# Two plain pieces per network, first outputs taken by ScalarE, and another order of the seven products

**Profiler page.** The page is one execution under the profiler, slowest core; times in us unless marked ns, Lnnn a source line. Parts: engine busy times, 40 slices in busy tenths (PEclk is TensorE's granted clock), DMA queues, the critical chain, the costliest instruction groups (busy, mean ns, idle before and its releaser), DMA issues.

```text
span 1447.3 us, 20933 instructions
## 1 busy us (share of the span) xinstructions
PE 1375.2 (95%) x7198; PEld 1244.4 (86%) x7198; DVE 887.8 (61%) x1676; ACT 493.8 (34%) x1002; POOL 427.4 (30%) x305
## 2 busy tenths in 40 slices
PE   5999599999999999999999999999999986999998
PEld 5998488899888999888999888999888975888887
DVE  8775876455655555655555655555555577666665
ACT  4772222433322223322223322223322343443332
POOL 5242422222343222243222243222242202223320
PEclk9999799999999999999999999999999998999999
DMA  7330000000011000011000011000011000001102
GB/s 233 104 101 31 30 29 30 30 30 29 30 44 43 29 29 29 29 43 43 29 29 29 29 43 43 29 29 29 29 43 43 29 1 29 30 30 34 40 15 88
DMA packets 23441, 60.41 MB, mean 42 GB/s; under 512 B 2656, under 2 KB 9824, under 8 KB 22368
## 3 DMA queue, kind: packets, MB, share of 16 engines
q1 hardware_dynamic: 23392, 59.80, 12.6%
HBM read 56.64 MB, written 3.15 MB: 41 GB/s over the span
## 4 chain that ended last, share of the span: by engine, by line
PE 89%; DVE 7%; ACT 2%; issue 1%; DMA 0%; ACTq 0%; DVEq 0%
PE bank L1311 15%; PE bank L1310 15%; PE bank L1312 15%; PE bank L1255 13%; PE bank L1258 13%; PE bank L1257 12%; PE bank L1155 2%; PE bank L1140 1%; DVE acc L1004 1%; ACT hid_hi L546 1%; PE bank L1121 1%; PE bank L1116 0%; PE bank L1117 0%; PE bank L1118 0%; DVE acc L1008 0%
## 5 line engine op out<-in xcount | busy, mean ns | idle before, releaser
L1310 PE MATMUL bank<-w_hi,hid_hi 128*128 128x512 f32 x960 | 376.7, 392 | 14.5 <-DVE acc L978 10.8
L1311 PE MATMUL bank<-w_lo,hid_hi 128*128 128x512 f32 x960 | 376.3, 392 | 0.0
L1312 PE MATMUL bank<-w_hi,hid_lo 128*128 128x512 f32 x960 | 376.3, 392 | 0.0
L390 POOL TENSOR_TENSOR w_lo<-raw_up,w_hi 128x1024 fp32r<-128x1024 f32 x40 | 97.5, 2437 | 916.7 <-ACT w_hi L420 916.7
L987 DVE SCALAR_TENSOR_TENSOR acc<-bank,prob,acc 128x512 f32<-128x512 f32 x348 | 255.8, 749 | 145.7 <-PE bank L1312 145.7
L1255 PE MATMUL bank<-xT_hi,w_hi 128*128 128x384 f32 x672 | 229.7, 342 | 21.1 <-DVE pair_sum L936 18.0
L1258 PE MATMUL bank<-xT_hi,w_lo 128*128 128x384 f32 x672 | 227.3, 338 | 0.0
L1310 PEld LDWEIGHTS bank<-w_hi,hid_hi 128*128 128x128 f32 x960 | 181.9, 189 | 52.7 <-DVE acc L978 11.2
L1257 PE MATMUL bank<-xT_lo,w_hi 128*128 128x384 f32 x672 | 226.6, 337 | 0.5 <-issue 0.5
L1312 PEld LDWEIGHTS bank<-w_hi,hid_lo 128*128 128x128 f32 x960 | 181.5, 189 | 38.2
L1311 PEld LDWEIGHTS bank<-w_lo,hid_hi 128*128 128x128 f32 x960 | 181.7, 189 | 36.9
(11 more groups left out here) (135 smaller groups left out, 1681.0 us busy)
## 6 DMA issues: line engine op xcount, KB each, us to landing
raw_up<-w_up SPq DMA_DIRECT2D x40, 512.0 KB, 3.3
raw_dn<-w_down SPq DMA_DIRECT2D x40, 512.0 KB, 3.3
k_sb<-k_band SPq DMA_DIRECT2D x4, 1024.0 KB, 8.2
v_sb<-v_band SPq DMA_DIRECT2D x4, 1024.0 KB, 10.1
y<-acc SPq DMA_DIRECT2D x12, 256.0 KB, 2.0
q_sb<-qT SPq DMA_DIRECT2D x8, 256.0 KB, 5.8
q_sb<-qT SPq DMA_DIRECT2D x8, 128.0 KB, 3.2
k_sb<-k_band SPq DMA_DIRECT2D x2, 512.0 KB, 7.1
```

What stands on the lines that cost most here:

```text
L390: pool.tensor_tensor(out=quarters(w1_lo, j), in0=raw_up[:, :, :].rearrange("p k (i n) -> p i k n", i=2), in1=f32(quarters(w1_hi, j)), op=A ...
L1310: pe.matmul(dst, hi, w2_hi[:, j % 2, f, :], start=(f == 0), stop=False)
L1311: pe.matmul(dst, hi, w2_lo[:, j % 2, f, :], start=False, stop=False)
L1312: last = pe.matmul(dst, lo, w2_hi[:, j % 2, f, :], start=False, stop=(f == 1))
```

**Old kernel.**

| | before |
|---|---|
| median of 3 runs (lowest to highest) | 1450.78 us (1450.31 to 1451.26) |
| the profiled execution: its time, its span | 1449.07 us, 1447.3 us |
| TensorE busy | 1375.2 us (95%) |
| VectorE, ScalarE, GpSimd busy | 887.8, 493.8, 427.4 us |
| share of TensorE in the chain that ended last | 89% |
| mean granted clock over the span | 0.982 |
| granted clock in 166 to 197 us | 0.88 |
| one VectorE sum or difference of 768 elements a partition in that chain (L1008) | 0.97 us |

**Task.**

```python
def _attn_ref(q, k, v, n_global, n_local):            # B, H, S, D = 2, 8, 768, 64
    scores = scale * np.matmul(q, k.transpose(0, 1, 3, 2)) + bias   # per-head slope times distance
    scores = np.where(keep, scores, -1000000000.0)    # 8 global keys or the last 96
    a = softmax(scores)
    return np.matmul(a, v)

def _moe_ref(x, w_gate, w1, w2):                      # N, D, E, F = 1536, 512, 8, 1024
    P = np.exp(x @ w_gate - (x @ w_gate).max())
    for _ in range(8):
        P /= P.sum(1, keepdims=True) + 1e-09
        P /= P.sum(0, keepdims=True) + 1e-09
        P *= N / E
    for e in range(E):
        h = np.maximum(x @ w1[e], 0.0)
        out += P[:, e:e + 1] * (h @ w2[e])
    return out

def _moe2_ref(x, w_in, w_out):                        # 512 -> 2048 -> 512
    h = x @ w_in
    g = h * (1.0 / (1.0 + np.exp(-1.702 * h)))
    return g @ w_out

x = _attn_ref(...)       # laid out as 1536 tokens x 512
return _moe2_ref(_moe_ref(x, ...), ...)
```

**Patch.** The second piece of each network is plain as well, so the token sums are first used in the third. They are made in another way: quarter by quarter, from the high and low parts, ten operations per half in place of six larger ones, in the storage of `w_sum` and in a new tile `kept`. The low part of the last block, which overwrites a block of the tokens, is made in the second piece. ScalarE rather than VectorE copies the outputs of each network's first piece into `acc`. The seven products are issued as M5 M7 M1 M2 M6 M3 M4 (before: M5 M7 M1 M2 M3 M4 M6), with a count for each of the last three, and the additions and activations follow in the order 0, 3, 1, 2 of the four tiles. The rounds of normalisation move to later places, and so does the scaling of `acc` by the first expert's share. Not shown: the counts of semaphores that follow from this.

```diff
+        kept = sb(moe, "kept", [P, B, 2, TH])
+        mix_x = w_sum[:, :, :, :].rearrange("p m k n -> p (m k n)").rearrange("p (k n) -> p k n", k=2)
         logitT = spare[0:2 * E, :, :].rearrange("p c n -> p (c n)")
-        mix = acc[:, TB:TT, :].rearrange("p t n -> p (t n)").rearrange("p (l k n) -> p l k n", l=2, k=KT)
...
-        DOWN = ((0, 1, 2, 3, 7, 4), (5, 6, 0, 1, 2, 3))
+        DOWN = ((0, 1, 2, 3, 7, 6), (4, 5, 0, 1, 2, 3))
+        ORDER = (0, 3, 1, 2)
+        PLAIN = (0, 1, MS, MS + 1)
...
+        ROUNDS = ((0, "end"), (1, "down"), (1, "end"), (2, "up"), (2, "down"), (2, "end"), (3, "up"), (3, "down"))
...
+                if isinstance(s, int) and s in (2, MS + 2):
+                    pool.wait_ge(s_mlo, 6 if s < MS else 12)
...
+                for n, k in enumerate(ORDER):
+                    if n == 1 and not plain:
+                        copy_sum(g, j, b)
+                    tile_done(g, n, plain)
+                    nc.scalar.activation(hidden(b, k), parts(j, b)[k], ACT.Relu).then_inc(s_hhi, 1)
...
+                sigmoid(1)
+                sigmoid(2)
+                first_part(1)
+                sigmoid(3)
+                first_part(2)
+                first_part(3)
+            def round_mix(b, m, n):
+                act.wait_ge(s_mix, (2 * m + b) * 10 + (3, 5, 8)[n])
+                what, value = ((T1, mix_x), (T2, kept[:, b, :, :]), (T3, mix_x))[n]
+                nc.scalar.copy(mixed_hi[:, b, what, :, :], value).then_inc(s_mhi, 1)
+            def round_last(b, m):
+                act.wait_ge(s_mix, (2 * m + b) * 10 + 10)
+                nc.scalar.copy(xT_hi[:, 0:2, half(b, 1)], kept[:, b, :, :]).then_inc(s_thi, 1)
+            def take_outputs(s, j, b, tiles=range(TB)):
+                for t in tiles:
+                    act.wait_ge(s_y, s * TT + (b * TB + t + 1))
+                    nc.scalar.copy(acc[:, b * TB + t, :], spot(j, DOWN[b][t])[:, :]).then_inc(s_yev, 1)
...
             relus(0, 0, 0, plain=True)
-            round_mix(0, 0)
+            weights(1, 1, plain=True)
+            for n in range(3):
+                round_mix(0, 0, n)
             relus(0, 0, 1, plain=True)
-            weights(1, 1)
-            round_mix(1, 0)
+            take_outputs(0, 0, 0)
             act.wait_ge(s_sink, SINK_BASE)
             nc.scalar.activation(prob[:, :, :], prob[:, :, :], ACT.Exp, bias=neg_lmax[:, 0:1])\
                 .then_inc(s_sexp, 1)
-            for s in range(1, PIECES):
+            round_mix(1, 0, 0)
+            round_mix(1, 0, 1)
+            take_outputs(0, 0, 1, range(3))
+            round_mix(1, 0, 2)
+            take_outputs(0, 0, 1, range(3, TB))
+            for b in range(B):
+                relus(1, 1, b, plain=True)
+                round_last(b, 0)
+            weights(2, 2)
+            for s in range(2, PIECES):
                 relus(s, s, 0)
-                if s == PIECES - 1:
+                relus(s, s, 1)
+                if s + 1 == PIECES:
                     act.wait_ge(s_sink, SINK_BASE + 8 * SINK_ROUNDS)
                     scale_first(range(TB))
-                relus(s, s, 1)
-                if s == PIECES - 1:
-                    scale_first(range(TB, TT))
                 weights(s + 1, s + 1)
 
-            def expert(e, last=False):
+            def expert(e, first=False, last=False):
                 for j in range(PIECES):
                     s = e * PIECES + j
+                    if first and j == 0:
+                        scale_first(range(TB, TT - 2))
                     relus(s, j, 0)
+                    if first and j == 0:
+                        scale_first(range(TT - 2, TT))
                     relus(s, j, 1)
                     weights(s + 1, j + 1, plain=last and j == PIECES - 1)
 
-            with act.Fori(1, E - 1) as e:
+            expert(1, first=True)
...
+            gelus(MS, MS, 0, plain=True)
+            weights(MS + 1, MS + 1, plain=True)
+            for n in range(3):
+                round_mix(0, 1, n)
+            gelus(MS, MS, 1, plain=True)
+            take_outputs(MS, MS, 0)
+            round_mix(1, 1, 0)
+            round_mix(1, 1, 1)
+            take_outputs(MS, MS, 1, range(3))
+            round_mix(1, 1, 2)
+            take_outputs(MS, MS, 1, range(3, TB))
+            for b in range(B):
+                gelus(MS + 1, MS + 1, b, plain=True)
+                round_last(b, 1)
+            weights(MS + 2, MS + 2)
...
-            def add_rest(g, j, b):
-
-                c11, c, d, a = parts(j, b)
+            def add_c22(g, j, b):
+                a = parts(j, b)[3]
                 dve.wait_ge(s_mcp, g * 3 + 3)
+                nc.vector.tensor_tensor(out=a, in0=a, in1=pair_sum[:, :], op=ALU.add).then_inc(s_add, 1)
+            def add_c12(g, j, b):
+                c = parts(j, b)[1]
+                dve.wait_ge(s_up, g * 6 + 5)
                 nc.vector.tensor_tensor(out=c, in0=c, in1=spare[:, 3, :], op=ALU.add).then_inc(s_add, 1)
+            def add_c21(g, j, b):
+                d = parts(j, b)[2]
+                dve.wait_ge(s_up, g * 6 + 6)
                 nc.vector.tensor_tensor(out=d, in0=d, in1=spare[:, 3, :], op=ALU.add).then_inc(s_add, 1)
-                nc.vector.tensor_tensor(out=a, in0=a, in1=pair_sum[:, :], op=ALU.add).then_inc(s_add, 1)
-
-            def relu_group(s, j, b, sink_round=None):
+            def relu_group(s, j, b):
                 g = s * 2 + b
                 add_pair(g, j, b)
                 relu_rest(g, j, b, 0)
-                add_rest(g, j, b)
-                if sink_round is not None:
-                    next_sink(sink_round)
-                for k in range(1, 4):
-                    relu_rest(g, j, b, k)
+                add_c22(g, j, b)
+                add_c12(g, j, b)
+                relu_rest(g, j, b, 1)
+                add_c21(g, j, b)
+                relu_rest(g, j, b, 2)
+                relu_rest(g, j, b, 3)
 
             def gelu_group(s, j, b):
                 g = s * 2 + b
                 add_pair(g, j, b)
                 gelu_product(g, j, b, 0)
-                add_rest(g, j, b)
+                add_c22(g, j, b)
                 gelu_rest(g, j, b, 0)
-                for k in range(1, 4):
-                    gelu_product(g, j, b, k)
-                for k in range(1, 4):
-                    gelu_rest(g, j, b, k)
+                add_c12(g, j, b)
+                gelu_product(g, j, b, 1)
+                add_c21(g, j, b)
+                gelu_product(g, j, b, 2)
+                gelu_rest(g, j, b, 1)
+                gelu_product(g, j, b, 3)
+                gelu_rest(g, j, b, 2)
+                gelu_rest(g, j, b, 3)
+            def relu_plain(s, j, b):
+                for n in range(4):
+                    relu_rest(s * 2 + b, j, b, n)
+                dve.sem_inc(s_add, 5)
+            def gelu_plain(s, j, b):
+                for n in range(4):
+                    gelu_product(s * 2 + b, j, b, n)
+                    gelu_rest(s * 2 + b, j, b, n)
+                dve.sem_inc(s_add, 5)
...
-                    if isinstance(s, int) and s in (0, MS):
-                        last = nc.vector.tensor_copy(acc[:, i, :], y)
+                    dve.wait_ge(s_yev, s * TT + (i + 1 - TT))
+                    if e is None:
+                        last = nc.vector.tensor_tensor(out=acc[:, i, :], in0=y, in1=acc[:, i, :], op=ALU.add)
...
+            mixes = [0]
+            def mixing(ins):
+                mixes[0] += 1
+                ins.then_inc(s_mix, 1)
+                dve.wait_ge(s_mix, mixes[0])
+            def quarter(x, b, kh, l):
+                return f32(x[:, 2 * kh:2 * kh + 2, half(b, l)])
+            def difference(b, plus, minus):
+                mixing(nc.vector.tensor_tensor(out=mix_x, in0=quarter(xT_hi, b, *plus), in1=quarter(xT_hi, b, *minus),
+                                               op=ALU.subtract))
+                mixing(nc.vector.tensor_tensor(out=mix_x, in0=quarter(xT_lo, b, *plus), in1=mix_x, op=ALU.add))
+                mixing(nc.vector.tensor_tensor(out=mix_x, in0=mix_x, in1=quarter(xT_lo, b, *minus), op=ALU.subtract))
+            def less(b, whole, value):
+                to = kept[:, b, :, :]
+                mixing(nc.vector.tensor_tensor(out=to, in0=quarter(xT_hi, b, *whole), in1=value, op=ALU.subtract))
+                mixing(nc.vector.tensor_tensor(out=to, in0=quarter(xT_lo, b, *whole), in1=to, op=ALU.add))
+            def mix_rest(b, m, n):
+                rests = (2 * m + b) * 3 + n + 1
+                what, value = ((T1, mix_x), (T2, kept[:, b, :, :]), (T3, mix_x))[n]
+                dve.wait_ge(s_mhi, rests)
+                nc.vector.tensor_tensor(out=mixed_lo[:, b, what, :, :], in0=value,
+                                        in1=f32(mixed_hi[:, b, what, :, :]), op=ALU.subtract).then_inc(s_mlo, 1)
+                dve.wait_ge(s_mlo, rests)
+            def mix_t2(b, m):
+                less(b, B22, mix_x)
+                mix_rest(b, m, 0)
```

(157 more changed lines are left out.)

100 lines of the change are left out of this document (17 added, 83 removed).

**Forecast.** TensorE was taken to bound the kernel, busy 892.33 of 893 us in the long middle; waiting could go. Sum: 1450.8 + 4.2 + 3 - 13 - 12 - 13 = 1420.0, stated as 1421 us, range 1411 to 1433.

**Outcome.** Change in run time: -2.2%.

The kernel after the change takes 1418.97 us (median of 4 runs, 1418.12 to 1419.33) against 1451.02 us before in the same comparison: ratio 0.9779, 95% interval 0.9762 to 0.9796, or 32.1 us less. Three quantities of this kind stand in the text: medians of several runs, spans of one profiled execution, and stages of such a span. Differences taken from one kind and from another disagree by up to about 3 us.

A forecast was written before the change was run, and what follows sets the result against it.

The forecast's parts named there:

- The waits that were to go: TensorE's waits for output copies, 16.9 us (first network) and 10.8 us (second), and for the pair sum, 18.0 us over ten places.
- the 18.0 us of waiting for the pair sum less a rest: Seven-product pieces: M6 needs only a copy and additions start earlier, so this wait mostly goes; 13 us won.
- The first pieces: First piece of each network: ScalarE taking the outputs shortens TensorE's waits; 13 and 12 us won.
- 5 to 6 us of waiting stay in each place: First piece of each network: half 1's hidden values still queue behind half 0's sums, leaving this much TensorE waiting.
- near 1212: Second network's first piece: said to have ended here before the change, and could end near 1194.
- the queue that was foreseen: First pieces, VectorE: half 1's hidden values wait behind half 0's sums, thirteen operations of 0.97 us and over.
- The price of the plain pieces: Second piece of each network: two plain pieces instead of seven-product ones add 2 x 12 x 0.173 = 4.2 us.
- The new small waits: Column sums behind the longer VectorE chain, and scaling moved to the next expert, cost 3 us.
- The way to a slower kernel: First pieces: ScalarE's strict order makes TensorE wait some 20 us each, clock stays low: 1453 us; slower given 0.04.

**Why the prediction was right, with two terms of its sum off.**

The forecast was 1421 us (1411 to 1433), faster; 1418.97 us was measured. The waits that were to go went, for the reasons given. The sizes of two terms were wrong by some 7 to 8 us each, in opposite directions, and that the total still came out about 2 us off is luck.

**The main cause of the gain is the order of the seven products with its additions: 21 us of 32.** With that part alone put into the kernel before, it took 1430.1 us against 1451.4 us. The forecast had 13 us for it, the 18.0 us of waiting for the pair sum less a rest. M3 and M4 wait for that sum of VectorE's, M6 only for a copy of ScalarE's, so with M6 ahead of them TensorE has work while the sum is made. The waits did what was forecast: 18.0 us became 5.4 us, 12.6 us less. The step that failed is to count the waits alone. By the timelines of the kernel with the order part alone, against the kernel before, the stages that this part touches became 20.9 us shorter: 7.8 us in the second network's last seven pieces, 8.5 us in the first network's pieces 1 to 3 (counted from 0), 2.2 us in the second network's first piece and 2.3 us in the 28 pieces of the middle, 0.08 us each, which had been counted as nothing. What the waits don't account for is:

- 2.8 us of low clock in the first network's piece 3. In the kernel before, the granted clock was 0.51 from 263 to 269 us, behind a wait of 3.06 us; with M6 moved alone the wait was still 2.86 us, but the clock behind it stayed at 1.00.
- 2.3 us in the middle. They are there in full with M6 moved alone.
- 2.2 us in the second network's first piece. Half of it is there with M6 moved alone, which does not touch that piece; the other half can be the order of its activations, which no run tested.
- About 1 us spread over the ten places.

Moving M6 alone gave 11.2 us of the 21 (1440.2 us). The other 10.0 us came when the additions run beside M3 and M4 as well, so that ScalarE comes 0.49 us sooner to the copies of the next half. In the second network's pieces TensorE's wait went from 1.64 us to 1.05 us with the first step and to 0.56 us with both. The division between the steps is uncertain by some microseconds: in the stages that each touches, the profiled executions show 12.1 us for the first and 7.7 us for the second, and the one with M6 moved alone had a granted clock of 0.75 in 134 to 142 us, where the other two had 1.00.

**The first pieces gave less than forecast.** The forecast had 13 and 12 us; the timelines show 7.8 and 8.6 us, and 2.2 us of the second are there with the order part alone. The step that failed is "5 to 6 us of waiting stay in each place". The waits that stayed are 5.0 and 8.1 us, and with the low clock behind them the down products of the two pieces took 24.3 and 27.3 us, where 16.4 us is their length without a wait: 7.9 and 10.9 us lost. Before, they took 35.3 and 35.9 us, so the down products alone gained 11.0 and 8.6 us; the forecast had put the end of the second one in the kernel before "near 1212", and it was 1213.6 us. In the first network 3.2 us of the gain were lost again in the up product, at a granted clock of 0.77 in 134 to 142 us, ahead of both of these waits; a run with the same TensorE code there did not show this.

Each token sum on VectorE had been reckoned at 0.97 us. Two of half 0's took 3.08 us each, because GpSimd was at work on the next weights. With GpSimd held until half 0's sums were through, they took 0.96 us, the waits fell to 0.8 and 4.0 us, and the kernel took 1411.5 us. The collision thus costs the changed kernel 7.5 us by the medians; in the profiled executions the stages that it touches became 6.3 us shorter. Part of it only moved: TensorE then waited 3.1 us for VectorE at the first column sums. The rest of the two waits is the queue that was foreseen: half 1's hidden values stand behind half 0's thirteen operations.

**That ScalarE takes the first outputs was rightly seen as what removes the long waits.** With VectorE taking them again, behind all sums, waits of 11.3 and 10.4 us returned and the kernel took 1445.9 us. That is also 15.7 us worse than the kernel with the order part alone: the longer chain of sums and the second plain piece lose time unless the copies leave VectorE.

**The price of the plain pieces held roughly.** The forecast had 4.2 us. An up product of the second piece takes 16.72 and 16.64 us in the changed kernel; with seven products it takes 14.90 us in the first network and 14.63 us where nothing waits, so 1.8 and 2.0 us each. What had not been seen is that a plain second piece also takes work from GpSimd at the moment of half 0's sums: with only one plain piece per network the waits for half 1's hidden values were 9.1 and 12.1 us, and the kernel took 1425.7 us, 6.7 us more than the changed one. Of the 4.0 us by which each wait grew, three come from sums slowed beside GpSimd and one from an operation more on VectorE.

**The new small waits** had been put at 3 us. The largest is a 2.1 us wait of TensorE for GpSimd's weights ahead of the second expert; with it, piece 3 and the first piece of the middle took 0.8 us longer than with the order part alone. The first up product began 1.3 us later in this execution, before anything that the change touches on TensorE. I have no cause for it; over the eight profiled executions this start lies between 122.9 and 126.9 us.

The way to a slower kernel that the forecast named, ScalarE's strict order making TensorE wait 20 us in each first piece, did not come: those waits were 5.0 and 8.1 us, and both for VectorE.

In sum, by medians: the forecast had -13 us for the order and -17.8 us for all the rest (-25 for the first pieces, +4.2, +3); measured were -21.2 us for the order part alone and -11.2 us from there to the changed kernel (1430.1 to 1419.0 us). By spans the two are -20.7 and -9.3 us.

**What to carry to other kernels.**

Where one engine is full and others feed it, sort the work so that the step which needs least comes first after each hand-over, and let the helpers' additions begin with a count of their own for each result: one moved product gave 11.2 us here and the earlier additions 10.0 us. When you add up waits to price such a change, read the clock behind them too: a wait can cost more than its length. When a helper's chain of operations decides a wait, look at what the other engines do at the same moment before you take its times from elsewhere in the trace. And measure the share of a part by adding it to the old kernel too: taking the order out of the new kernel, with the additions left as they were arranged for it, cost 34 us, and adding the whole part to the old kernel gave 21 us.

**What the runs showed of the hardware.**

Where both read two operands from SBUF, VectorE and GpSimd took turns by whole instructions in these traces. A difference of two SBUF tensors (768 elements a partition) took 0.96 us alone and 3.08 us beside GpSimd: one that started at 143.33 us ended at 146.41 us, 0.81 us behind GpSimd's that ended at 145.60 us, and the next, from 146.45 us, ended at 149.53 us, 0.82 us behind GpSimd's that ended at 148.71 us. GpSimd's own second operation took 3.15 us instead of 2.42. The Trainium skill, page "SBUF — State Buffer", section "Who interferes with whom", says that a VectorE instruction with two SBUF inputs contends with a GpSimd instruction that reads SBUF. It also says that the port pair the two engines share is an exclusive lock. The trace agrees with both.

VectorE's operations that read one operand from PSUM were not slowed. In the run with GpSimd held back, second network, GpSimd's two subtractions ran beside VectorE's products and differences of hidden values, and all kept their times (timeline, GpSimd, then VectorE):

```profile
1166.14 2.40 POOL L399 TENSOR_TENSOR w_lo<-raw_up,w_hi 128x1024 fp32r<-128x1024 f32 x1 [40.44 <-DVE mixed_lo L1079]
1168.47 2.42 POOL L407 TENSOR_TENSOR w_lo<-raw_dn,w_hi 128x1024 fp32r<-128x1024 f32 x1
...
1167.63 0.56 DVE L965 TENSOR_TENSOR bank<-bank,spare 128x384 f32<-128x384 f32 x1
```

The same section of the Trainium skill's page says that a VectorE instruction with at most one SBUF input, outside the modes that use both ports for one tensor, does not contend with GpSimd. These rows agree.

A wait of a few microseconds was followed by a low clock in some places and not in others. Behind a wait of 3.06 us in the kernel before, 17 matmuls started every 0.32 us instead of 0.17 us, at a granted clock of 0.51 in 263 to 269 us, the lower of the two levels (1.2 of 2.4 GHz); that cost 2.8 us. Behind a wait of 2.86 us in the same place, with M6 moved alone, the clock was 1.00. With the old order of products in the changed kernel, waits of 1.82 us in the second network's last six pieces were followed by the lower level in four of them and by the full clock in two. In the kernel before, seven waits of 1.64 us in the second network were all followed by the full clock. What decides it, these runs do not show.
